# Three 66-column values matmuls into one sum, with the copy-out on ACT and the rounding of q, k and phi on DVE

## The chip, the cores and the metric

One core of a Trainium2 chip runs the whole program as one launch. The metric is the device time of that launch in microseconds (us), as the median of the runs shown. The engines are TensorE (PE, its weight loads PEld), VectorE (DVE), ScalarE (ACT), GpSimd (POOL) and SyncE (SP, which issues DMAs here).

## The reference, cut to what matters

Three layers follow each other: an attention with a compressive memory, a gated MLP over 2304 tokens, and a mixture of 8 experts. The change is in the attention alone, for B, H, S, D = 4, 8, 576, 64:

```python
scores = scale * np.matmul(q, k.transpose(0, 1, 3, 2))
scores = np.where(causal, -1000000000.0, scores)
scores = scores - scores.max(-1, keepdims=True)
a = np.exp(scores)
a /= a.sum(-1, keepdims=True) + 1e-09
local = np.matmul(a, v)
q_p = phi(q)
mem_ret = np.einsum('bhsd,bhde->bhse', q_p, M_prev)
mem_norm = np.einsum('bhsd,bhd->bhs', q_p, z_prev)[..., None] + 1e-06
mem_out = mem_ret / mem_norm
return (g * mem_out + (1 - g) * local).astype(np.float32)
```

with phi(x) = where(x > 0, x, exp(x) - 1) + 1 and one gate g per head.

## The kernel before

Precise products are made of two parts: an operand is rounded to a high part (type fp32r), the low part is the difference, and high times high, high times low and low times high are summed in PSUM. In `attention_program` (lines 44 to 525) the 32 heads go in 16 pairs. A head has 5 row tiles (four of 128 rows, one of 64), so there are 160 steps g = 5h + i. The order of each engine is written out by hand, and semaphores join the engines.

- **PE**, lines 370 to 376: in iteration g it runs `score_tile(g)`, `turn_probs(g - 2)` and `value_product(g - 4)`. A score tile i multiplies one block of stacked q with 128(i + 1) columns of stacked k, high and low, and adds the causal mask with a small matmul. `turn_probs` transposes the i + 1 blocks of probabilities (L342) into one of two PSUM buffers `turned`; it waits for the low part of two steps before. `value_product` (L346 to L367) writes into one of two PSUM buffers `heads_out`: one 130-column matmul for the memory (L356: both parts of M and z side by side), and for each of the i + 1 blocks of keys a 130-column matmul (L363: high probabilities times high and low values side by side) and a 66-column one (L365: low probabilities times high values). It begins with a wait for `o_ready` of the step two before.
- **ACT**, lines 426 to 440: `exponent(g)`, then `high_probs(g - 2)` (rounds the transposed probabilities), and in the first steps of a pair `scale_k`, `phi_negative` and `phi_exponent` of the next pair.
- **DVE**, lines 515 to 525: `row_max(g)`, `low_probs(g - 3)` (L488), `gather_out(g - 5)` (L497: adds the two halves of each 130-column sum of `heads_out` into `o_sb`, one of two buffers by head; for row tile 0 of a head it waits until POOL has read the head two before, `parts_done`), the `coefficients` (1 / denominator times gate) once a head, and `phi_sum` once a pair.
- **POOL**, lines 293 to 304: for each pair `split_qk` (rounds q and k, L239 and L241, and subtracts), `split_v` (which first waits until PE has finished the values of the pair before the last), `finish_head` of the even head (L280, L282, L285: reads `o_sb`, writes the output tile), `split_phi`, `split_gv` and `finish_head` of the odd head.
- **SP**, lines 197 to 217: stacks the parts of q, k and phi by DMA from SBUF to SBUF, loads the pair after, stores the finished pair.

Of the kernel before, what the change touches and what calls it, by code (L numbers as in the profile page):

```python
# [4 lines left out]
F32 = mybir.dt.float32  # L5
# [3 lines left out]
ALU = mybir.AluOpType  # L9
ACT = mybir.ActivationFunctionType  # L10
AX = mybir.AxisListType

P = 128
B, H, S, D = 4, 8, 576, 64
# [29 lines left out]
def attention_program(nc, sh, gv_chunks, q_pairs, k_pairs, v_pairs, mz_pairs, beta, rms_g, x_dram):  # L44
    NT = -(-S // P)
    FULL = S // P
# [3 lines left out]
    STEPS = NT * B * H  # L50
    DV = D + 1
    W = FULL * P + P
    SCORE_BANKS = ((0, 1, 2, 3, 0), (2, 3, 0, 1, 2))

    with ExitStack() as ctx:
# [6 lines left out]
        def sem(name):  # L62
            return ctx.enter_context(nc.semaphore(name))
# [46 lines left out]
        phi_ready = sem("phi_ready")  # L110
        split_chain = sem("split_chain")
        phi_high = sem("phi_high")
        qk_split = sem("qk_split")
# [22 lines left out]
        GV_FROM = 2  # L136
        PADS = 18

# [3 lines left out]
        def gv_chunk(n):  # L142
            return n - GV_FROM if 0 <= n - GV_FROM < NCHUNK else None
# [76 lines left out]
        def _(pool):  # L220
# [14 lines left out]
            def split_qk(n):  # L235
                pool.wait_ge(qk_loaded, 32 * (n + 1))
                if n > 0:
                    pool.wait_ge(qk_stacked, 16 * QK_STACKS * n)
                pool.tensor_copy(qH[:, :], q_raw[:, :]).then_inc(split_chain, 1)  # L239
                pool.wait_ge(k_scaled, n + 1)  # L240
                pool.tensor_copy(kH[:, :], k_raw[:, :]).then_inc(split_chain, 1)  # L241
                pool.wait_ge(split_chain, 7 * n + 1)
                pool.tensor_tensor(qL[:, :], q_raw[:, :], qH[:, :].bitcast(F32), ALU.subtract).then_inc(split_chain, 1)
                pool.wait_ge(split_chain, 7 * n + 2)
                pool.tensor_tensor(kL[:, :], k_raw[:, :], kH[:, :].bitcast(F32), ALU.subtract).then_inc(qk_split, 1)

            def split_v(n):
                pool.wait_ge(v_loaded, 32 * (n + 1))
                if n >= 2:
                    pool.wait_ge(pv_done, 2 * NT * (n - 1))  # L250
                vo, mo = v_hl[n % 2], mz_hl[n % 2]
                pool.tensor_copy(vo[:, :, :, 0, 0:D], v_raw[:, :, :, :]).then_inc(split_chain, 1)
                pool.tensor_copy(mo[:, :, 0, :], mz_raw[:, :, :]).then_inc(split_chain, 1)
                pool.wait_ge(split_chain, 7 * n + 5)
                pool.tensor_tensor(mo[:, :, 1, :], mz_raw[:, :, :], mo[:, :, 0, :].bitcast(F32), ALU.subtract
                                   ).then_inc(split_chain, 1)
                pool.tensor_tensor(vo[:, :, 0, 1, 0:D], v_raw[:, :, 0, :], vo[:, :, 0, 0, 0:D].bitcast(F32),
                                   ALU.subtract).then_inc(split_chain, 1)
                pool.wait_ge(split_chain, 7 * n + 7)
                pool.tensor_tensor(vo[:, :, 1, 1, 0:D], v_raw[:, :, 1, :], vo[:, :, 1, 0, 0:D].bitcast(F32),  # L260
                                   ALU.subtract).then_inc(v_split, 1)

            def split_phi(n):
                pool.wait_ge(phi_ready, n + 1)
                if n > 0:
                    pool.wait_ge(phi_stacked, 16 * PHI_STACKS * n)
                pool.tensor_copy(phiH[:, :], phi_e[:, :]).then_inc(phi_high, 1)
                pool.wait_ge(phi_high, n + 1)
                pool.tensor_tensor(phiL[:, :], phi_e[:, :], phiH[:, :].bitcast(F32), ALU.subtract
                                   ).then_inc(phi_split, 1)  # L270
# [21 lines left out]

            for n in range(-1, PAIRS + 1):
                if n + 1 < PAIRS:
                    split_qk(n + 1)
                    split_v(n + 1)
                if n >= 1:
                    finish_head(2 * n - 2)
                if n + 1 < PAIRS:
                    split_phi(n + 1)  # L300
                if gv_chunk(n) is not None:
                    split_gv(gv_chunk(n))
                if n >= 1:
                    finish_head(2 * n - 1)

        @block.tensor
        def _(pe):
# [38 lines left out]
            def value_product(g):  # L346
                h, i = g // NT, g % NT
                n, a = h // 2, h % 2
                rows = P if i < FULL else TAIL
                out = heads_out[g % 2]  # L350
                if a == 0 and i == 0:
                    pe.wait_ge(v_split, n + 1)
                    pe.wait_ge(phi_stacked, 16 * PHI_STACKS * (n + 1))
                if g >= 2:
                    pe.wait_ge(o_ready, g - 1)
                pe.matmul(out[:, 2 * DV:4 * DV], phi_st[n % 2][a][:, P * i:P * i + P],  # L356
                          mz_hl[n % 2][:, a, :, :].rearrange("p t c -> p (t c)"),
                          start=True, stop=True, skip_group_check=True)
                pe.wait_ge(low_done, g + 1)
                for j in range(i + 1):  # L360
                    part = slice(j * rows, j * rows + P)
                    values = v_hl[n % 2][:, j, a, :, :].rearrange("p t c -> p (t c)")
                    pe.matmul(out[:, 0:2 * DV], pTH[g % 2][:, part], values, start=False, stop=False,  # L363
                              skip_group_check=True)
                    last = pe.matmul(out[:, 0:DV + 1], pTL[g % 2][:, part], values[:, 0:DV + 1], start=False, stop=(j == i),  # L365
                                     skip_group_check=True)
                last.then_inc(pv_done, 1)  # L367
# [11 lines left out]
        def _(act):  # L379
# [38 lines left out]
            def high_gv(c):  # L418
                act.wait_ge(gv_loaded, 16 * (c + 1))
                act.activation(gvH[:, gv_part(c)], gv_raw[:, gv_part(c)], ACT.Copy).then_inc(gv_high, 1)  # L420

            act.wait_ge(pads_ready, PADS)
            scale_k(0)
            phi_negative(0)
            phi_exponent(0)
            for g in range(STEPS + 2):
                if g < STEPS:
                    exponent(g)
                if 0 <= g - 2 < STEPS:
                    high_probs(g - 2)  # L430
                n = g // (2 * NT)
                if n + 1 < PAIRS:
                    if g % (2 * NT) == 0:
                        scale_k(n + 1)
                    if g % (2 * NT) == 1:
                        phi_negative(n + 1)
                    if g % (2 * NT) == 2:
                        phi_exponent(n + 1)
                if g % (2 * NT) == 5 and gv_chunk(n) is not None:
                    high_gv(gv_chunk(n))  # L440

        @block.vector
        def _(dve):
            dve.memset(eps[:, 0:1], 1e-9).then_inc(gate_chain, 1)
            dve.memset(eps[:, 1:2], 1e-6).then_inc(gate_chain, 1)
            for i in range(2):
                dve.memset(o_sb[i][TAIL:P, FULL, :], 1.0).then_inc(pads_ready, 1)
                dve.memset(v_hl[i][:, :, :, 0, D].bitcast(F32), 1.0).then_inc(pads_ready, 1)
                dve.memset(v_hl[i][:, :, :, 1, D].bitcast(F32), 0.0).then_inc(pads_ready, 1)
                for a in range(2):  # L450
                    dve.memset(q_st[i][a][:, S:W].bitcast(F32), 0.0).then_inc(pads_ready, 1)
                    dve.memset(phi_st[i][a][:, S:W].bitcast(F32), 0.0).then_inc(pads_ready, 1)
# [37 lines left out]

            def gather_out(g):
                h, i = g // NT, g % NT
                rows = P if i < FULL else TAIL
                dve.wait_ge(pv_done, g + 1)
                if i == 0 and h >= 2:
                    dve.wait_ge(parts_done, 2 * (h - 1))
                dve.tensor_reduce(o_sb[h % 2][0:rows, i, :].rearrange("p (m c) -> p m c", m=2),  # L497
                                  heads_out[g % 2][0:rows, 0:4 * DV].rearrange("p (m t c) -> p m c t", m=2, t=2),
                                  AX.X, ALU.add).then_inc(o_ready, 1)

            def coefficients(h):
# [7 lines left out]
                if h >= 2:  # L509
                    dve.wait_ge(parts_done, 2 * (h - 1))  # L510
                dve.tensor_tensor(coef[a][:, :, :], rden[:, :, :], gates[:, h:h + 1, :].to_broadcast([P, NT, 2]),
                                  ALU.mult).then_inc(coef_ready, 1)

            phi_sum(0)
            for g in range(STEPS + 6):
                if g < STEPS:
                    row_max(g)
                if 0 <= g - 3 < STEPS:
                    low_probs(g - 3)
                if 0 <= g - 5 < STEPS:  # L520
                    gather_out(g - 5)
                if g >= 10 and g % NT == 0:
                    coefficients(g // NT - 2)
                if g % (2 * NT) == 4 and g // (2 * NT) + 1 < PAIRS:
                    phi_sum(g // (2 * NT) + 1)

# [1035 lines left out]
```

## Time and profile before

| what | us |
|---|---|
| median of 3 runs | 1464.2 (1457.93 to 1467.02) |
| the profiled execution's own time | 1462.1 |
| its span, first to last instruction | 1460.4 |
| PE's part in the attention, first to last matmul | 24.6 to 409.7 |
| busy over the span: PE, DVE, ACT, POOL | 1215.6, 847.5, 550.7, 581.4 |

The span begins with the attention, the gated MLP follows from about 418 us on, the experts end it. Times in the rows below are from the span's start. A matmul on fp32 data comes with a weight load of its own (PEld). The clock that PE is granted (PEclk) is a share of 2.4 GHz: 1.00 is 2.4 GHz, 0.50 is 1.2 GHz.

### The profile page before, as it was taken

The page shows a single profiled execution, that of the slowest core. Times are in us where ns is not written, and L with a number is a line of the kernel's source. Part 1 is how long each engine was busy: PE and PEld are TensorE (multiplying, and loading weights), DVE is VectorE, ACT ScalarE, POOL GpSimd, SP SyncE. Part 2 cuts the span into 40 slices and gives each one's busy share as a digit, 9 for nine tenths or more (in the row PEclk, how much of TensorE's full clock was granted, in tenths as well). Part 3 has the DMA queues.
Part 4 walks back from the last instruction along what each step waited for, and adds up shares of the span by engine and source line. Part 5 has one row for each costly group of instructions (what it writes and reads, how often), then busy time and mean ns, then how long its engine had stood idle before and what let it go on. Part 6 is the DMA issues. An engine that isn't in the chain of part 4 may idle for free. (4 is left out here: it accounts for less than half of the span.)

```text
span 1460.4 us, 21933 instructions
## 1 busy us (share of the span) xinstructions
PE 1215.6 (83%) x6132; PEld 1000.6 (69%) x6132; DVE 847.5 (58%) x1614; ACT 550.7 (38%) x1096; POOL 581.4 (40%) x611
## 2 busy tenths in 40 slices
PE   2998888888969999999999999557767777777775
PEld 2887777878858888888888888445555555555554
DVE  2465656665643234333333433268888888888985
ACT  2354545454431112111112111045545555554553
POOL 5467667676420000000000000045556655555663
PEclk9587878787879999999999999869999999999998
DMA  6757586766330000000000000340030614400400
GB/s 137 172 150 200 151 205 172 193 159 172 82 105 18 20 15 15 29 15 15 29 15 15 15 22 7 131 140 29 24 135 29 214 56 144 142 24 27 138 19 1
DMA packets 66939, 123.43 MB, mean 85 GB/s; under 512 B 9946, under 2 KB 21506, under 8 KB 66886
## 3 DMA queue, kind: packets, MB, share of 16 engines
q1 hardware_dynamic: 62278, 111.27, 26.7%
q0 software_dynamic: 4608, 11.51, 2.8%
q8 instruction: 26, 0.43, 0.1%
q14 instruction: 27, 0.22, 0.0%
HBM read 70.60 MB, written 16.23 MB: 59 GB/s over the span
## 5 line engine op out<-in xcount | busy, mean ns | idle before, releaser
L1450 DVE TENSOR_TENSOR wL<-w_sb,wH 128x512 fp32r<-128x512 f32 x250 | 278.1, 1143 | 29.0 <-ACT wH L1331 25.6
L1220 POOL TENSOR_TENSOR wL<-w_sb,wH 128x512 fp32r<-128x512 f32 x150 | 209.7, 1424 | 37.5 <-ACT wH L1331 37.1
L735 POOL DMA_INDIRECT idlist<-ids,pos x18 | 18.9, 1048 | 449.4 <-DVE pos L975 449.4
L1331 ACT ACTIVATE wH<-w_sb 128x512 fp32r x300 | 166.4, 619 | 37.1 <-issue 22.1
L920 DVE TENSOR_TENSOR gs<-pg,sig 128x512 f32<-128x512 f32 x54 | 37.3, 692 | 244.5 <-ACT sig L858 244.5
L1270 PE MATMUL ph<-wH,cxH 128*128 128x512 f32 x200 | 86.2, 431 | 74.3 <-DVE wL L1450 69.6
L363 PE MATMUL heads_out<-v_hl,pTH 128*128 128x130 f32 x480 | 148.0, 350 | 0.0
L1270 PE MATMUL pyc<-wH,hH 128*128 128x512 f32 x200 | 93.0, 465 | 55.9 <-DVE hL L1466 55.9
L365 PE MATMUL heads_out<-v_hl,pTL 128*128 128x66 f32 x480 | 134.1, 288 | 0.0
L858 ACT ACTIVATE sig<-pg 128x512 f32<-128x512 f32 x54 | 32.3, 598 | 248.8 <-PE pv L772 248.8
L365 PEld LDWEIGHTS heads_out<-v_hl,pTL 128*128 128x128 f32 x480 | 117.1, 244 | 0.0
L363 PEld LDWEIGHTS heads_out<-v_hl,pTH 128*128 128x128 f32 x480 | 116.9, 244 | 0.0
L403 ACT ACTIVATE probs<-scores,neg_max 128x128 f32<-128x128 f32 (+3 forms) x128 | 67.5, 527 | 108.3 <-DVE neg_max L475 108.0
L1270 PEld LDWEIGHTS ph<-wH,cxH 128*128 128x128 f32 x200 | 38.2, 191 | 101.8 <-DVE wL L1450 89.6
L342 PE MATMUL turned<-ident,probs 128*128 128x128 f32 (+1 forms) x480 | 91.9, 308 | 16.4 <-DVE pTL L488 15.4
L475 DVE TENSOR_REDUCE neg_max<-scores 128x1 f32<-128x128 f32 (+3 forms) x128 | 62.2, 486 | 71.7 <-PE scores L323 71.6
L1446 DVE CAST wH<-w_sb 128x512 fp32r x100 | 94.3, 943 | 0.0
L1270 PEld LDWEIGHTS pyc<-wH,hH 128*128 128x128 f32 x200 | 43.5, 218 | 69.3 <-DVE hL L1466 61.8
L769 PE MATMUL pg<-gvH,xH 128*128 128x512 f32 x216 | 89.4, 414 | 1.4 <-DVE xL L928 1.4
L416 ACT ACTIVATE pTH<-turned 128x128 fp32r<-128x128 f32 (+4 forms) x160 | 69.2, 433 | 56.7 <-PE heads_out L365 56.1
L790 PE MATMUL py<-woH,sH 128*128 128x512 f32 x216 | 87.5, 405 | 1.6 <-DVE sL L928 1.4
L497 DVE TENSOR_REDUCE o_sb<-heads_out 128x130 f32<-128x260 f32 (+1 forms) x160 | 66.7, 417 | 34.5 <-POOL x_sb L282 32.2
(188 smaller groups left out, 3159.9 us busy)
## 6 DMA issues: line engine op xcount, KB each, us to landing
w_sb<-w SPq DMA_DIRECT2D x64, 512.0 KB, 4.1
kH_st<-kH SPq DMA_DIRECT2D x64, 144.0 KB, 2.8
kL_st<-kL SPq DMA_DIRECT2D x64, 144.0 KB, 3.0
gv_raw<-gv_chunks SPq DMA_DIRECT2D x12, 512.0 KB, 5.2
v_raw<-v_pairs SPq DMA_DIRECT2D x16, 320.0 KB, 3.9
y_mid<-yr SPq DMA_DIRECT2D x18, 264.0 KB, 2.1
q_raw<-q_pairs SPq DMA_DIRECT2D x16, 288.0 KB, 3.7
k_raw<-k_pairs SPq DMA_DIRECT2D x16, 288.0 KB, 4.9
```

Of the source, the lines that this page charges most:

```text
L342: last = pe.transpose(turned[g % 2][:, j * rows:(j + 1) * rows], probs[g % 4][0:rows, j * P:(j + 1) * P], ident[0:rows, 0:rows])
L363: pe.matmul(out[:, 0:2 * DV], pTH[g % 2][:, part], values, start=False, stop=False, skip_group_check=True)
L365: last = pe.matmul(out[:, 0:DV + 1], pTL[g % 2][:, part], values[:, 0:DV + 1], start=False, stop=(j == i), skip_group_check=True)
L403: act.activation(probs[g % 4][:, 0:P * (i + 1)], scores[:, bank:bank + P * (i + 1)], ACT.Exp, bias=neg_max[:, g % 4:g % 4 + 1]).then_inc(e ...
L416: act.activation(pTH[g % 2][:, 0:w], turned[g % 2][:, 0:w], ACT.Copy).then_inc(high_done, 1)
L769: pe.matmul(pg[b][:, :], xH[:, k, :], w[:, 0, k, cols], start=start, stop=stop)
L790: pe.matmul(py[:, :], sH[:, k, :], woH[:, k, :], start=(k == 0), stop=False)
L1220: pool.tensor_tensor(wL[:, half, i, :], raw(slot, half, i), wH[:, half, i, :].bitcast(F32), ALU.subtract).then_inc(w_low_pool, 1)
L1270: pe.matmul(dst, high, wH[:, half, i, :], start=first, stop=False)
L1331: act.activation(wH[:, half, i, :], raw(slot, half, i), ACT.Copy).then_inc(w_high_act, 1)
L1446: dve.tensor_copy(wH[:, half, i, :], raw(slot, half, i)).then_inc(w_high_dve, 1)
L1450: dve.tensor_tensor(wL[:, half, i, :], raw(slot, half, i), wH[:, half, i, :].bitcast(F32), ALU.subtract).then_inc(w_low_dve, 1)
```

## The change

`value_product` no longer makes the high and low parts of the values side by side: all three products (high x high, high x low, low x high) go into the same 66 columns, so that the sum is complete in PSUM. The memory's matmul becomes two of 66 columns. `heads_out` then holds 132 finished columns, and ACT copies them (`copy_out`) at the head of its iteration, five steps behind; DVE's `gather_out` is gone. ACT's `high_probs` now stands before `exponent`. DVE takes over the rounding of q, k and phi from POOL. POOL finishes the even head first, and subtracts the values in one instruction.

```diff
-    DV = D + 1
+    DV = D + 2
...
-                pe.matmul(out[:, 2 * DV:4 * DV], phi_st[n % 2][a][:, P * i:P * i + P],
-                          mz_hl[n % 2][:, a, :, :].rearrange("p t c -> p (t c)"),
-                          start=True, stop=True, skip_group_check=True)
+                for part in range(2):
+                    pe.matmul(out[:, DV:2 * DV], phi_st[n % 2][a][:, P * i:P * i + P], mz_hl[n % 2][:, a, part, :],
+                              start=(part == 0), stop=(part == 1), skip_group_check=True)
                 pe.wait_ge(low_done, g + 1)
                 for j in range(i + 1):
                     part = slice(j * rows, j * rows + P)
-                    values = v_hl[n % 2][:, j, a, :, :].rearrange("p t c -> p (t c)")
-                    pe.matmul(out[:, 0:2 * DV], pTH[g % 2][:, part], values, start=False, stop=False,
-                              skip_group_check=True)
-                    last = pe.matmul(out[:, 0:DV + 1], pTL[g % 2][:, part], values[:, 0:DV + 1], start=False, stop=(j == i),
+                    vH, vL = (v_hl[n % 2][:, j, a, half, :] for half in range(2))
+                    pe.matmul(out[:, 0:DV], pTH[g % 2][:, part], vH, start=False, stop=False, skip_group_check=True)
+                    pe.matmul(out[:, 0:DV], pTH[g % 2][:, part], vL, start=False, stop=False, skip_group_check=True)
+                    last = pe.matmul(out[:, 0:DV], pTL[g % 2][:, part], vH, start=False, stop=(j == i),
                                      skip_group_check=True)
...
+            def copy_out(g):
+                h, i = g // NT, g % NT
+                rows = P if i < FULL else TAIL
+                act.wait_ge(pv_done, g + 1)
+                if i == 0 and h >= 2:
+                    act.wait_ge(parts_done, 2 * (h - 1))
+                act.activation(o_sb[h % 2][0:rows, i, :], heads_out[g % 2][0:rows, 0:2 * DV], ACT.Copy
+                               ).then_inc(o_ready, 1)
...
+            for g in range(STEPS + 5):
+                if 0 <= g - 5 < STEPS:
+                    copy_out(g - 5)
+                if 0 <= g - 2 < STEPS:
+                    high_probs(g - 2)
                 if g < STEPS:
                     exponent(g)
-                if 0 <= g - 2 < STEPS:
-                    high_probs(g - 2)
...
+            def high_q(n):
+                dve.wait_ge(qk_loaded, 32 * (n + 1))
+                if n > 0:
+                    dve.wait_ge(qk_stacked, 16 * QK_STACKS * n)
+                dve.tensor_copy(qH[:, :], q_raw[:, :]).then_inc(qk_high, 1)
...
+                n = g // (2 * NT) + 1
+                if n < PAIRS:
+                    if g % (2 * NT) == 0:
+                        high_q(n)
+                    if g % (2 * NT) == 1:
+                        high_k(n)
+                    if g % (2 * NT) == 3:
+                        phi_sum(n)
+                    if g % (2 * NT) == 4:
+                        high_phi(n)
```

On PE, around the values of row tile 0, between the last score tile of a head and the transposes of tile 3, the rows of the kernel before are:

```order
L332 MATMUL scores<-causal_bf,ident_bf 128x64
L342 MATMUL turned<-ident,probs 128x128 x3
L356 MATMUL heads_out<-mz_hl,phi_st 128x130
L363 MATMUL heads_out<-v_hl,pTH 128x130
L365 MATMUL heads_out<-v_hl,pTL 128x66
L321 MATMUL scores<-kH_st,q_st 128x128
L322 MATMUL scores<-kL_st,q_st 128x128
L323 MATMUL scores<-causal_bf,ident_bf 128x128
L342 MATMUL turned<-ident,probs 128x128 x4
```

In the changed kernel the same piece, with its own line numbers, is:

```order
L327 MATMUL scores<-causal_bf,ident_bf 128x64
L337 MATMUL turned<-ident,probs 128x128 x3
L352 MATMUL heads_out<-mz_hl,phi_st 128x66 x2
L358 MATMUL heads_out<-v_hl,pTH 128x66
L359 MATMUL heads_out<-v_hl,pTH 128x66
L360 MATMUL heads_out<-v_hl,pTL 128x66
L316 MATMUL scores<-kH_st,q_st 128x128
L317 MATMUL scores<-kL_st,q_st 128x128
L318 MATMUL scores<-causal_bf,ident_bf 128x128
L337 MATMUL turned<-ident,probs 128x128 x4
```

Nothing changed place on PE; the values of row tile 0 became five matmuls in place of three, and those of tile i became 2 + 3(i + 1) in place of 1 + 2(i + 1).

On POOL, one pair of heads of the kernel before, from the splitting of q and k on:

```order
L239 CAST qH<-q_raw 128x576
L241 CAST kH<-k_raw 128x576
L243 TENSOR_TENSOR qL<-q_raw,qH 128x576
L245 TENSOR_TENSOR kL<-k_raw,kH 128x576
L252 CAST v_hl<-v_raw 128x10x64
L253 CAST mz_hl<-mz_raw 128x2x65
L255 TENSOR_TENSOR mz_hl<-mz_raw,mz_hl 128x2x65
L257 TENSOR_TENSOR v_hl<-v_raw,v_hl 128x5x64
L260 TENSOR_TENSOR v_hl<-v_raw,v_hl 128x5x64
L280 TENSOR_TENSOR att_part<-o_sb,coef 128x320
L282 TENSOR_TENSOR x_sb<-o_sb,coef 128x5x64
L285 TENSOR_TENSOR x_sb<-x_sb,att_part 128x5x64
```

And the same stretch of POOL in the changed kernel:

```order
L275 TENSOR_TENSOR att_part<-o_sb,coef 128x320
L277 TENSOR_TENSOR x_sb<-o_sb,coef 128x5x64
L280 TENSOR_TENSOR x_sb<-x_sb,att_part 128x5x64
L240 TENSOR_TENSOR qL<-q_raw,qH 128x576
L242 TENSOR_TENSOR kL<-k_raw,kH 128x576
L249 CAST v_hl<-v_raw 128x10x64
L250 CAST mz_hl<-mz_raw 128x2x66
L252 TENSOR_TENSOR mz_hl<-mz_raw,mz_hl 128x2x66
L255 TENSOR_TENSOR v_hl<-v_raw,v_hl 128x10x64
```

The finishing of the even head (the first three rows) has moved ahead of all the splitting of the next pair, and the two casts of q and k are gone from POOL.

## Rows read from the trace of the kernel before

**Rows 1.** Windows; after the window its length, busy us (instructions), clock, DMA.
```profile
core 0: us, PE busy (x) PEld busy (x) DVE busy (x) ACT busy (x) POOL busy (x), PEclk, DMA share, GB/s
24.60:409.70 385.10, 338.71 (x2144) 303.06 (x2144) 231.69 (x587) 188.53 (x377) 247.53 (x270) 0.77 0.64 162
...
193.50:217.40 23.90, 20.67 (x136) 18.50 (x135) 14.59 (x38) 12.22 (x24) 16.87 (x18) 0.79 0.71 190
...
185.00:195.10 10.10, 9.58 (x45) 8.69 (x44) 4.96 (x13) 3.82 (x8) 6.28 (x6) 0.50 1.02 259
195.10:208.70 13.60, 10.89 (x92) 9.70 (x90) 9.42 (x26) 8.37 (x16) 10.45 (x13) 1.00 0.51 120
...
27.90:31.30 3.40, 1.74 (x14) 1.43 (x14) 1.64 (x3) 3.25 (x7) 3.17 (x4) 1.00 0.76 159
...
31.30:62.00 30.70, 30.70 (x144) 27.95 (x144) 15.02 (x38) 12.90 (x27) 13.61 (x17) 0.50 0.70 162
```

**Rows 2.** Waits up to 500 us: who waited for whom, total us, times, longest.
```profile
DVE o_sb L497 <- POOL x_sb L282: 32.2, 14, 2.4
...
PE heads_out L356 <- DVE o_sb L497: 30.0, 15, 2.2
...
PE turned L342 <- DVE pTL L488: 15.4, 44, 0.6
```

**Rows 3.** Timeline, all engines, the stall of one pair; start, length, instruction, idle before.
```profile
205.53 0.72 POOL L280 TENSOR_TENSOR att_part<-o_sb,coef 128x320 f32<-128x320 f32 x1
...
207.04 0.43 DVE L497 TENSOR_REDUCE o_sb<-heads_out 128x130 f32<-128x260 f32 x1 [2.36 <-POOL x_sb L282]
...
207.53 0.33 PE L356 MATMUL heads_out<-mz_hl,phi_st 128*128 128x130 f32 x1 [2.21 <-DVE o_sb L497]
```

**Rows 4.** Timeline of weight loads (PEld): first at 2.4 GHz, then at 1.2 GHz.
```profile
200.14 0.19 PEld L363 LDWEIGHTS heads_out<-v_hl,pTH 128*128 128x128 f32 x1
...
201.03 0.19 PEld L329 LDWEIGHTS scores<-kH_st,q_st 128*128 128x128 f32 x1
...
209.99 0.34 PEld L363 LDWEIGHTS heads_out<-v_hl,pTH 128*128 128x128 f32 x1
210.21 0.34 PEld L365 LDWEIGHTS heads_out<-v_hl,pTL 128*128 128x128 f32 x1
...
211.70 0.33 PEld L321 LDWEIGHTS scores<-kH_st,q_st 128*128 128x128 f32 x1
```

**Rows 5.** Timeline of PE at 1.2 GHz, one head, up to the clock's rise at 62.0.
```profile
45.08 0.88 PE L342 MATMUL turned<-ident,probs 128*128 128x128 f32 x3
...
54.18 0.46 PE L363 MATMUL heads_out<-v_hl,pTH 128*128 128x130 f32 x1
54.43 0.36 PE L365 MATMUL heads_out<-v_hl,pTL 128*128 128x66 f32 x1
54.60 0.77 PE L321 MATMUL scores<-kH_st,q_st 128*128 128x512 f32 x1
...
58.37 0.59 PE L329 MATMUL scores<-kH_st,q_st 128*128 128x288 f32 x1
...
59.56 0.88 PE L342 MATMUL turned<-ident,probs 128*128 128x128 f32 x3
...
61.33 0.94 PE L342 MATMUL turned<-ident,probs 128*128 128x128 f32 x4
```

**Rows 6.** Timeline of ACT and PE at the start of the attention.
```profile
28.05 0.68 ACT L385 ACTIVATE k_raw<-k_raw 128x576 f32<-128x576 f32 x1 [1.90 <-DMA k_raw<-k_pairs]
...
29.14 0.44 PE L342 MATMUL turned<-ident,probs 128*128 128x128 f32 x2 [1.05 <-ACT probs L403]
```

**Rows 7.** One line each of POOL and DVE: duration ns min/median/max.
```profile
L239 POOL CAST qH<-q_raw x16: 662/664/670, 4.6 to 357.9; 128x576 fp32r<-128x576 f32 x16
...
L1446 DVE CAST wH<-w_sb x100: 410/420/1522, 958.3 to 1448.2; 128x512 fp32r x100
...
L497 DVE TENSOR_REDUCE o_sb<-heads_out x160: 407/418/429, 33.4 to 409.8; 128x130 f32<-128x260 f32 x128, 64x130 f32<-64x260 f32 x32
```

More of the change, by code:

```diff
@@ L111, in attention_program @@
         split_chain = sem("split_chain")
+        qk_high = sem("qk_high")
         phi_high = sem("phi_high")
@@ L136, in attention_program @@
         GV_FROM = 2
-        PADS = 18
+        PADS = 20
         def gv_part(c):
@@ L235, in split_qk @@
             def split_qk(n):
-                pool.wait_ge(qk_loaded, 32 * (n + 1))
                 if n > 0:
                     pool.wait_ge(qk_stacked, 16 * QK_STACKS * n)
[L239 to L242, printed above, removed]
+                pool.wait_ge(qk_high, 2 * n + 1)
                 pool.tensor_tensor(qL[:, :], q_raw[:, :], qH[:, :].bitcast(F32), ALU.subtract).then_inc(split_chain, 1)
-                pool.wait_ge(split_chain, 7 * n + 2)
+                pool.wait_ge(qk_high, 2 * n + 2)
                 pool.tensor_tensor(kL[:, :], k_raw[:, :], kH[:, :].bitcast(F32), ALU.subtract).then_inc(qk_split, 1)
@@ L253, in split_v @@
                 pool.tensor_copy(mo[:, :, 0, :], mz_raw[:, :, :]).then_inc(split_chain, 1)
-                pool.wait_ge(split_chain, 7 * n + 5)
+                pool.wait_ge(split_chain, 4 * n + 3)
                 pool.tensor_tensor(mo[:, :, 1, :], mz_raw[:, :, :], mo[:, :, 0, :].bitcast(F32), ALU.subtract
                                    ).then_inc(split_chain, 1)
[L257 to L260, printed above, removed]
+                pool.wait_ge(split_chain, 4 * n + 4)
+                pool.tensor_tensor(vo[:, :, :, 1, 0:D].rearrange("p t a c -> p (t a) c"),
+                                   v_raw[:, :, :, :].rearrange("p t a c -> p (t a) c"),
+                                   vo[:, :, :, 0, 0:D].bitcast(F32).rearrange("p t a c -> p (t a) c"),
                                    ALU.subtract).then_inc(v_split, 1)
             def split_phi(n):
-                pool.wait_ge(phi_ready, n + 1)
                 if n > 0:
                     pool.wait_ge(phi_stacked, 16 * PHI_STACKS * n)
-                pool.tensor_copy(phiH[:, :], phi_e[:, :]).then_inc(phi_high, 1)
                 pool.wait_ge(phi_high, n + 1)
@@ L293, in _ @@
             for n in range(-1, PAIRS + 1):
+                if n >= 1:
+                    finish_head(2 * n - 2)
                 if n + 1 < PAIRS:
@@ L297, in _ @@
                 if n >= 1:
-                    finish_head(2 * n - 2)
+                    finish_head(2 * n - 1)
                 if n + 1 < PAIRS:
@@ L302, in _ @@
                     split_gv(gv_chunk(n))
-                if n >= 1:
-                    finish_head(2 * n - 1)
         @block.tensor
@@ L425, in _ @@
             phi_exponent(0)
-            for g in range(STEPS + 2):
+            for g in range(STEPS + 5):
[3 more added lines that the diff above has]
+                    high_probs(g - 2)
                 if g < STEPS:
                     exponent(g)
-                if 0 <= g - 2 < STEPS:
-                    high_probs(g - 2)
                 n = g // (2 * NT)
@@ L438, in _ @@
                         phi_exponent(n + 1)
-                if g % (2 * NT) == 5 and gv_chunk(n) is not None:
+                if g < STEPS and g % (2 * NT) == 5 and gv_chunk(n) is not None:
                     high_gv(gv_chunk(n))
@@ L447, in _ @@
                 dve.memset(o_sb[i][TAIL:P, FULL, :], 1.0).then_inc(pads_ready, 1)
+                dve.memset(v_hl[i][:, :, :, 0, D + 1].bitcast(F32), 0.0).then_inc(pads_ready, 1)
                 dve.memset(v_hl[i][:, :, :, 0, D].bitcast(F32), 1.0).then_inc(pads_ready, 1)
-                dve.memset(v_hl[i][:, :, :, 1, D].bitcast(F32), 0.0).then_inc(pads_ready, 1)
+                dve.memset(v_hl[i][:, :, :, 1, D:DV].bitcast(F32), 0.0).then_inc(pads_ready, 1)
                 for a in range(2):
@@ L489, in low_probs @@
                                   ALU.subtract).then_inc(low_done, 1)
[L491 to L499, printed above, removed]
             def coefficients(h):
@@ L512, in coefficients, with high_k, high_phi @@
                                   ALU.mult).then_inc(coef_ready, 1)
+            def high_q(n):
[3 more added lines that the diff above has]
+                dve.tensor_copy(qH[:, :], q_raw[:, :]).then_inc(qk_high, 1)
+            def high_k(n):
+                dve.wait_ge(k_scaled, n + 1)
+                dve.tensor_copy(kH[:, :], k_raw[:, :]).then_inc(qk_high, 1)
+            def high_phi(n):
+                dve.wait_ge(phi_ready, n + 1)
+                if n > 0:
+                    dve.wait_ge(phi_stacked, 16 * PHI_STACKS * n)
+                dve.tensor_copy(phiH[:, :], phi_e[:, :]).then_inc(phi_high, 1)
+            high_q(0)
+            high_k(0)
             phi_sum(0)
+            high_phi(0)
             for g in range(STEPS + 6):
@@ L519, in _ @@
                     low_probs(g - 3)
-                if 0 <= g - 5 < STEPS:
-                    gather_out(g - 5)
                 if g >= 10 and g % NT == 0:
                     coefficients(g // NT - 2)
-                if g % (2 * NT) == 4 and g // (2 * NT) + 1 < PAIRS:
-                    phi_sum(g // (2 * NT) + 1)
+                n = g // (2 * NT) + 1
[8 more added lines that the diff above has]
+                        high_phi(n)
 def gated_mlp_program(nc, sh, x_dram, w_out, w_router, w1, w2, y_dram, idlist_dram):
@@ L1541 @@
     vt[:, :, 0:S] = inputs["v"].reshape(pairs, 2, S, D)
-    mz = np.concatenate([inputs["M_prev"], inputs["z_prev"][..., None]], axis=3).reshape(pairs, 2, D, D + 1)
+    mz = np.zeros((pairs, 2, D, D + 2), np.float32)
+    mz[..., 0:D] = inputs["M_prev"].reshape(pairs, 2, D, D)
+    mz[..., D] = inputs["z_prev"].reshape(pairs, 2, D)
     arrays = {
```

## The prediction

> **What bounds the kernel now.** I read the windows first, stage by stage. The attention's PE part lasts 385.1 us, and PE is busy in 338.71 of them; the other engines and the DMAs (share 0.64) have room [rows 1]. So PE is the bound, but it isn't PE at one speed: a pair of heads takes 23.90 us, of which about 10.1 run at 0.50 (1.2 GHz) and about 13.6 at 1.00 (2.4 GHz) [rows 1]. The waits then name PE's largest stall: PE waits 30.0 us in 15 times for DVE's gather, which waits 32.2 us in 14 times for POOL [rows 2]. The timeline shows one of them: POOL reaches the even head only at 205.53, DVE may overwrite its buffer at 207.04, and PE has stood still for 2.21 us when it goes on at 207.53 [rows 3]. The granted clock falls about 1 us behind it and comes back about 10 us later: the stall costs 2.2 us a pair by itself and some 5 us through the clock.
>
> Last, what a small matmul costs. The weight loads of the values start at even distances, whatever the width of the matmul between them (130 or 66 columns): 200.14 to 201.03 is 8 loads, 0.111 us each, at 2.4 GHz, and 209.99 to 211.70 is 8 loads, 0.214 us each, at 1.2 GHz [rows 4]. The weight load is the price here, the columns hide under it.
>
> **The change part by part.**
>
> *PE, added.* Values of tile i: 1 + 2(i + 1) matmuls become 2 + 3(i + 1), so a head has 55 in place of 35, 20 more; 32 heads have 640 more. Each has a weight load: 20 x 0.111 = 2.2 us a head at 2.4 GHz, 20 x 0.214 = 4.3 us at 1.2 GHz. A train of nothing but 66-column matmuls isn't in the trace; the bounds are the two distances between starts at 1.2 GHz: 0.17 behind a 66-column matmul (54.43 to 54.60) and 0.25 behind a 130-column one (54.18 to 54.43) [rows 5]. I take 0.214, because the loads' own distances show no difference between the two.
>
> By the Trainium skill (TensorE: Matmul & The Clock Gate, "LDWEIGHTS (loading the stationary operand)") a load goes by the 128 columns of the weights, which is an estimate of 107 ns; the trace agrees at 2.4 GHz (0.111) and shows the double at 1.2 GHz. By the same page's "Back-to-back issue gap" for a matmul alone the price goes with the moving columns, 198 in place of 196 for a block, and the change would add nothing; rows 4 speak against that.
>
> *DVE.* 160 gathers of 0.418 us go [rows 7]. Three casts of 128x576 a pair come; POOL needed 0.664 each, and a DVE cast of similar size lasts 0.42 at best and 1.52 when it meets POOL's work [rows 7], so 0.5 to 1.7 each. That is 1.4 to 5.1 us added against 4.2 removed a pair; DVE is busy in 14.59 of 23.90 [rows 1], so PE hides either. High_q adds a wait for the load of q and k; behind it on DVE stand the coming maxima. In the steady state the load is long there; at the start it isn't (below).
>
> *ACT.* 160 copies of 132 columns, estimated at the DVE gather's 0.4 or less each, add up to 4 us a pair to 12.22 busy of 23.90 [rows 1]: hidden. Each copy waits for values that PE finished an iteration earlier; behind it wait the rounding and the exponent, whose readers stand one and two PE iterations later.
>
> *POOL.* Two casts (and the one of phi) leave it, 2 us of 16.87 a pair, and the even head is finished first instead of behind the splitting. Its `coefficients` are ready at the pair's first step, the copy that needs the buffer stands five steps later: the 2.2 us stall goes. What is late next are the waits of the transposes for DVE's low parts, 15.4 us in 44 times [rows 2].
>
> *SP.* Its order is the same; stacks start behind the same subtractions of POOL, some 2.3 us later in a pair behind the finished head, with most of a pair to spare.
>
> **The clock decides.** If the clock followed stalls alone, removing one would win. The rows say otherwise. From 31.3 to 62.0 PE was busy in 30.70 of 30.70 us and stayed at 0.50 [rows 1]. So a PE that never waits isn't enough here. It had fallen to that level behind the start, where PE was busy in only 1.74 of 3.40 us [rows 1]. What PE did before the rise at 62.0 was the densest piece of a head: the wide score matmuls from 58.37, the transposes from 59.56, the short values of tile 0 and the next scores, up to 61.33 [rows 5]. The same piece one head before (around 45.08) brought no rise [rows 5]: the kernel before is at the edge of it. The change puts 5 loads in place of 3 into the middle of that piece, 17 in place of 11 ahead of it and 8 in place of 5 behind. A piece that raised the clock only sometimes is drawn out by narrow matmuls and their loads, so I expect no rise at all once the clock is low.
>
> It will be low from the start. PE's first matmul comes as before; then ACT waits for the load of the next pair until 28.05 and PE stands 1.05 us for the exponent [rows 6]. In the changed kernel DVE's high_q(1) waits for that same load too, with the maximum of step 1 behind it, so this hole grows by about 1 us. After it the order is the steady one.
>
> *Sum for that case.* A head at 1.2 GHz without a wait is 59.56 - 45.08 = 14.48 us before [rows 5], and 14.48 + 20 x 0.214 = 18.76 after. 32 heads: 600 us. Waits at both ends, from the 1.66 us of the start [rows 1], about 1 more there and the end's drain: 4 us. The PE part is 604 in place of 385.1, which is +219. Against the profiled execution's 1462.1 that is 1681; the median is 2.1 higher, so 1682. With 0.17 a load 55 loads a head are 9.35 in place of 11.8: 77 us less, 1605; with 0.25 they are 13.75: 63 more, 1745.
>
> **The rivals.**
>
> *The clock stays at 2.4 GHz* (faster). The stall that precedes every fall is gone, and between 195.1 and 208.7 the clock held through small waits [rows 1]. A pair of before all at 2.4 GHz: 20.67 busy, of it 9.58 in the low stretch, which halves: 15.9. Plus 40 x 0.111 = 4.4 and 0.6 of small waits: 20.9 in place of 23.9. 16 x 3.0 = 48 less: 1414. Against it: the hole of the start, and the 30.7 us without a rise. By the Trainium skill (TensorE: Matmul & The Clock Gate, "Part 1: The HAM clock gate") sustained activity releases the throttle, so a PE that is kept busy would run at the upper level, which is this case; the row from 31.3 to 62.0 contradicts it for this stream of matmuls.
>
> *The clock goes on alternating as before* (slower). One rise and one fall a pair at the mean 0.79 of rows 1, with the stall replaced by other small ones: 20.9 / 0.79 = 26.5 a pair, 2.6 x 16 = 42 more: 1504. For it: 14 pairs alike before. Against it: rises came at the edge.
>
> *Long at 2.4 GHz, then low to the end.* At 20.9 and 37.5 us a pair, 13 pairs at the upper level would cancel out: no change, or anything between 1414 and 1682.
>
> **How the numbers follow.** Low for the whole attention 0.76 (its own range 1660 to 1705, with the loads' price as the spread), always at 2.4 GHz 0.10, alternating 0.08, mixtures 0.06, of which half within 1% of before or close to it. The range reaches from the alternating case to the likeliest one's top, 1495 to 1705, and leaves out the fast case and the dearest load. Faster by over 1% (about what a measurement of this kernel can tell from no change) 0.10, within 1% 0.03, slower by over 1% 0.87.
>
> **What would show it.** Right: the attention's PE part some 600 us long at 0.50 throughout, PE busy without a gap, loads 0.214 apart, and the waits of L497's successor for POOL gone. The forecast is wrong if the clock column shows 1.00 in the middle of the attention; the size is wrong if the loads of the 66-column matmuls stand at 0.17 or 0.25. If PE's part is short of 340 us, the fast rival holds.

## The result and the profile after

| kernel | median us | runs | ratio to before, 95% interval |
|---|---|---|---|
| before | 1465.6 | 4, 1457.9 to 1469.3 | |
| changed | 1676.4 | 4, 1672.2 to 1681.7 | 1.1448 [1.1388, 1.1507] |

The change makes the program 211 us slower. The profiled execution took 1672.2 us with a span of 1670.5; PE's part of the attention lies between 25.11 and 625.44, 600.3 us in place of 385.1. The page's first part and its clock row:

```profile
PE 1473.9 (88%) x6772; PEld 1252.6 (75%) x6772; DVE 843.1 (50%) x1504; ACT 569.4 (34%) x1256; POOL 543.2 (33%) x547
...
PEclk9999999999999998999999999997789999999998
```

The windows that answer to [rows 1], the whole attention first:

```profile
core 0: us, PE busy (x) PEld busy (x) DVE busy (x) ACT busy (x) POOL busy (x), PEclk, DMA share, GB/s
24.60:628.00 603.40, 598.06 (x2784) 555.92 (x2784) 223.77 (x476) 207.30 (x537) 212.40 (x213) 0.99 0.41 104
...
193.50:217.40 23.90, 23.90 (x111) 22.08 (x111) 8.56 (x19) 7.93 (x21) 5.19 (x5) 1.00 0.41 107
```

PE is busy without a gap, and yet in these 23.90 us it does 111 matmuls; before it did 136 and waited in between. **The clock column must be read with care here.** A trace holds the changes of the clock; ahead of the first one that it holds, the column says 1.00. In this trace the first is a rise at 616.8, so nearly the whole attention lies ahead of it, and its 1.00 is no reading. The rows on either side of the rise both say 1.00, yet the second does twice as many matmuls a us (32 in 3.30 us, against 79 in 16.70):

```profile
600.00:616.70 16.70, 16.70 (x79) 15.40 (x78) 4.00 (x9) 4.61 (x14) 1.54 (x3) 1.00 0.07 19
616.80:620.10 3.30, 3.30 (x32) 3.19 (x31) 1.56 (x5) 1.83 (x6) 2.21 (x3) 1.00 0.00 0
```

So the level is read from the distances of the weight loads, set beside those of [rows 4]:

```profile
111.16 0.33 PEld L358 LDWEIGHTS heads_out<-v_hl,pTH 128*128 128x128 f32 x1
111.37 0.33 PEld L359 LDWEIGHTS heads_out<-v_hl,pTH 128*128 128x128 f32 x1
111.58 0.33 PEld L360 LDWEIGHTS heads_out<-v_hl,pTL 128*128 128x128 f32 x1
...
112.44 0.33 PEld L316 LDWEIGHTS scores<-kH_st,q_st 128*128 128x128 f32 x1
```

Six loads start in 1.28 us, 0.213 apart, each 0.33 long: the 1.2 GHz rows of before. The median distance of the values' loads is 0.213 or 0.214 in every 20 us of the attention. Here are the starts of three heads:

```profile
112.51 0.56 PE L316 MATMUL scores<-kH_st,q_st 128*128 128x256 f32 x1
...
131.26 0.56 PE L316 MATMUL scores<-kH_st,q_st 128*128 128x256 f32 x1
...
150.01 0.56 PE L316 MATMUL scores<-kH_st,q_st 128*128 128x256 f32 x1
```

A head takes 18.75 us, and 32 of them are the attention. The waits of the stretch up to 700 us:

```profile
ACT pTH L411 <- PE heads_out L360: 384.0, 158, 4.1
POOL att_part L275 <- DVE coef L508: 257.2, 32, 17.3
DVE neg_max L482 <- PE scores L318: 253.4, 110, 10.9
```

The largest are waits of other engines, for PE or for something behind it. The wait of [rows 2], PE for the gather and the gather for POOL, is gone, and nothing was won by that.

### The profile page after: what moved, and what is told of

It is laid out like the page before. It is cut to its first block and busy times, and to the rows that moved or that the text cites. A ratio compares the mean times of both kernels' runs of the same rounds, so it can differ in the third digit from the quotient of the medians.

```text
span 1670.5 us, 23229 instructions
## 1 busy us (share of the span) xinstructions
PE 1473.9 (88%) x6772; PEld 1252.6 (75%) x6772; DVE 843.1 (50%) x1504; ACT 569.4 (34%) x1256; POOL 543.2 (33%) x547
## 5 line engine op out<-in xcount | busy, mean ns | idle before, releaser
L360 PE MATMUL heads_out<-v_hl,pTL 128*128 128x66 f32 x480 | 192.2, 400 | 0.0
L358 PE MATMUL heads_out<-v_hl,pTH 128*128 128x66 f32 x480 | 192.1, 400 | 0.0
L359 PE MATMUL heads_out<-v_hl,pTH 128*128 128x66 f32 x480 | 192.1, 400 | 0.0
L360 PEld LDWEIGHTS heads_out<-v_hl,pTL 128*128 128x128 f32 x480 | 159.1, 331 | 0.0
L358 PEld LDWEIGHTS heads_out<-v_hl,pTH 128*128 128x128 f32 x480 | 159.0, 331 | 0.0
L359 PEld LDWEIGHTS heads_out<-v_hl,pTH 128*128 128x128 f32 x480 | 159.0, 331 | 0.0
L337 PE MATMUL turned<-ident,probs 128*128 128x128 f32 (+1 forms) x480 | 121.3, 390 | 2.3 <-ACT probs L398 1.5
L275 POOL TENSOR_TENSOR att_part<-o_sb,coef 128x320 f32<-128x320 f32 x32 | 25.2, 789 | 257.2 <-DVE coef L508 257.2
L316 PE MATMUL scores<-kH_st,q_st 128*128 128x128 f32 (+3 forms) x128 | 78.6, 614 | 25.1 <-DMA kL_st<-kL 25.1
L352 PE MATMUL heads_out<-mz_hl,phi_st 128*128 128x66 f32 x320 | 98.6, 402 | 0.0
```

What stands on the lines that cost most here:

```text
L316: pe.matmul(out, qT, high[:, 0:cols], start=True, stop=False)
L337: last = pe.transpose(turned[g % 2][:, j * rows:(j + 1) * rows], probs[g % 4][0:rows, j * P:(j + 1) * P], ident[0:rows, 0:rows])
L352: pe.matmul(out[:, DV:2 * DV], phi_st[n % 2][a][:, P * i:P * i + P], mz_hl[n % 2][:, a, part, :], start=(part == 0), stop=(part == 1), ski ...
L358: pe.matmul(out[:, 0:DV], pTH[g % 2][:, part], vH, start=False, stop=False, skip_group_check=True)
L359: pe.matmul(out[:, 0:DV], pTH[g % 2][:, part], vL, start=False, stop=False, skip_group_check=True)
L360: last = pe.matmul(out[:, 0:DV], pTL[g % 2][:, part], vH, start=False, stop=(j == i), skip_group_check=True)
```

## Experiments

Each was run beside the kernel before on the same chip, 4 runs each and 10 of e6. The ratios are to those runs of before, with medians of 1462.1 us (e1 to e4), 1459.5 (e5 to e7) and 1461.8 (e8, e9).

| kernel | median us | ratio, 95% interval |
|---|---|---|
| e1: before, POOL's even head first | 1425.0 | 0.9749 [0.9702, 0.9797] |
| e2: changed, but POOL's order and casts of before | 1676.8 | 1.1473 [1.1431, 1.1515] |
| e3: changed, two of three values matmuls 132 wide | 1679.8 | 1.1478 [1.1432, 1.1525] |
| e4: changed, without high x low | 1491.3 | 1.0221 [1.0175, 1.0267] |
| e7: changed, all three 198 wide | 1416.1 | 0.9695 [0.9657, 0.9734] |
| e6: before, low matmul 130 wide | 1457.2 | 0.9973 [0.9947, 0.9998] |
| e5: e1 and e6 together | 1430.2 | 0.9793 [0.9736, 0.9849] |
| e9: before, both values matmuls 260 wide | 1424.7 | 0.9745 [0.9714, 0.9777] |
| e8: e9 and e1 together | 1388.1 | 0.9491 [0.9457, 0.9525] |

**e1: POOL's new order alone, on the kernel before.**

```diff
+                if n >= 1:
+                    finish_head(2 * n - 2)
                 if n + 1 < PAIRS:
                     split_qk(n + 1)
...
-                    finish_head(2 * n - 2)
+                    finish_head(2 * n - 1)
...
-                if n >= 1:
-                    finish_head(2 * n - 1)
```

> The kernel before with POOL's new order alone: the even head is finished ahead of the splitting; wide values matmuls, gather and casts stay. Theory (the clock decides, and it was PE's stall that made it fall once a pair): no fall once it has risen at about 62 us; a pair needs some 16.5 us in place of 23.9, 14 pairs, 1350 to 1370 us. Rival (the stall costs only itself, the clock goes on alternating): 14 x 2.2 = 31 us less, about 1434 us.

The stall is gone, and the kernel is 2.5% faster, by 37 us where the rival said 31. But the clock still falls once in nearly every pair. The waits up to 400 us (the last line is what is left of the stall), and one pair in windows:

```profile
PE scores L321 <- DMA kL_st<-kL: 27.8, 3, 24.4
...
PE turned L342 <- DVE pTL L488: 13.8, 38, 0.7
...
PE heads_out L356 <- DVE o_sb L497: 0.5, 1, 0.5
```

```profile
128.09:141.75 13.66, 12.61 (x104) 11.19 (x103) 11.70 (x30) 9.64 (x20) 11.96 (x15) 1.00 0.69 180
141.75:148.57 6.82, 6.82 (x33) 6.18 (x32) 2.99 (x8) 2.47 (x6) 4.82 (x4) 0.50 0.96 240
148.57:162.23 13.66, 12.60 (x104) 11.17 (x103) 11.68 (x30) 9.75 (x20) 11.99 (x15) 1.00 0.74 184
```

Here a pair takes 20.48 us in place of 23.90, and the low stretch is 6.82 in place of 10.1. It isn't so to the end: from 326.5 to 367.0 the clock is low throughout.

```profile
326.50:367.00 40.50, 40.41 (x186) 36.72 (x187) 20.04 (x51) 13.66 (x28) 9.32 (x12) 0.50 0.25 61
```

The clock also falls where PE stands for only 1.05 of 13.66 us, so the theory that the stall alone brings a fall is wrong. What does bring it isn't shown.

**e2: the matmuls and ACT's copy alone.** The changed kernel with POOL's order of before and with the rounding of q, k and phi back on POOL.

```diff
+                pool.tensor_copy(qH[:, :], q_raw[:, :]).then_inc(qk_high, 1)
...
+                pool.tensor_copy(kH[:, :], k_raw[:, :]).then_inc(qk_high, 1)
...
-            high_q(0)
-            high_k(0)
```

> The three 66-column matmuls and ACT's copy alone, on POOL's order of before and with q, k and phi rounded on POOL. Theory (the narrow stream alone keeps PE at 1.2 GHz): 1665 to 1690 us, weight loads 0.214 us apart throughout, the attention's PE part 595 to 605 us. Rival (the low clock comes from the longer hole at the start, which DVE's rounding of q made): the clock rises, about 1500 us.

Its time is the changed kernel's, within the intervals, and PE's part is 600.8 us, both as the theory said. The matmuls, with ACT's copy and ACT's new order, make the whole loss; POOL's order and the moved casts are worth nothing while PE runs at 1.2 GHz. PE's rows at the start:

```profile
28.92 0.69 PE L343 MATMUL turned<-ident,probs 128*128 128x128 f32 x2 [0.30 <-ACT probs L404]
29.26 0.59 PE L330 MATMUL scores<-kH_st,q_st 128*128 128x288 f32 x1
```

The hole is 0.30 us, smaller than the 1.05 of [rows 6], and the attention stays at 1.2 GHz all the same. So no larger hole is needed for a low clock.

**e3: wider, by a little.** Two of the three values matmuls read the high and low parts side by side (132 columns, half of them unread).

```diff
...
-                    pe.matmul(out[:, 0:DV], pTH[g % 2][:, part], vH, ...
+                    pe.matmul(out[:, 0:2 * DV], pTH[g % 2][:, part], both, ...
...
-                    last = pe.matmul(out[:, 0:DV], pTL[g % 2][:, part], vH, ...
+                    last = pe.matmul(out[:, 0:2 * DV], pTL[g % 2][:, part], both, ...
```

> The changed kernel with the same number and order of matmuls, but two of the three values matmuls of a block are 132 columns wide in place of 66; the further columns go to a part of the buffer that nobody reads. Theory (the weight load hides the columns, and the wide stream lets the clock rise): matmuls cost no more each, the clock rises in the first pairs, 1405 to 1440 us. Rival (the 640 further loads themselves keep the clock low): 1.2 GHz to the end, about 1676 us.

The theory misses: no change, and the loads still 0.21 apart.

```profile
99.95 0.33 PEld L359 LDWEIGHTS heads_out<-v_hl,pTH 128*128 128x128 f32 x1
100.16 0.33 PEld L360 LDWEIGHTS heads_out<-v_hl,pTH 128*128 128x128 f32 x1
```

That left two readings open: the number of loads, or matmuls that were still too narrow. e4 and e7 take them apart. In e3, as in e7, the memory's sum also moves to other columns of the buffer and ACT's copy reads two separate pieces; e3 shows that this alone doesn't lift the clock.

**e4: fewer loads, as narrow as ever.** The product high x low goes, a head has 40 loads in place of 55.

```diff
-                    pe.matmul(out[:, 0:DV], pTH[g % 2][:, part], vL, ...
```

> The changed kernel without the product of high probabilities and low values: two 66-column matmuls a block, 40 loads a head in place of 55 (35 before the change). That product is left out of the result. Theory (narrow matmuls keep the clock low): a head of 14.48 + 5 x 0.214 = 15.55 us at 1.2 GHz, 32 of them, about 1577 us, although there is less to compute than in the kernel before. Rival (the number of loads decides): 40 is near 35, the clock rises, 1400 to 1440 us.

The time lies between theory and rival, and both miss. The clock rises four times, the first time at 127.9, and four stretches of the windows show what the level is worth:

```profile
97.00:127.90 30.90, 30.90 (x146) 28.29 (x144) 13.04 (x31) 13.09 (x34) 14.52 (x14) 1.00 0.53 135
127.90:158.60 30.70, 28.75 (x243) 25.89 (x241) 20.88 (x52) 21.64 (x58) 23.36 (x23) 1.00 0.74 186
158.60:278.10 119.50, 118.97 (x552) 109.19 (x552) 51.60 (x115) 50.79 (x131) 55.16 (x53) 0.50 0.60 154
278.10:308.80 30.70, 29.83 (x253) 27.01 (x252) 24.65 (x55) 23.25 (x61) 25.63 (x26) 1.00 0.67 174
```

The 1.00 of the first window again lies ahead of the first recorded change; its 146 matmuls give it away beside the 243 of the next one. One fall, at 158.6, comes while PE stands in a wait that the change brought:

```profile
157.26 0.79 DVE L514 CAST qH<-q_raw 128x576 fp32r<-128x576 f32 x1 [1.95 <-DMA k_raw<-k_pairs]
...
159.13 0.45 PE L337 MATMUL turned<-ident,probs 128*128 128x128 f32 x1 [1.77 <-DVE pTL L494]
```

DVE's rounding of q waits for the load of the next pair, and PE waits behind it. In the 4 us ahead of the falls at 308.8 and 363.4 PE had stood for no more than 0.51 us, so that wait isn't needed for a fall. A kernel that leaves a third of the products out is slower than before by 2.2%, but it still has 5 loads a head more, which at 0.111 to 0.214 each are 18 to 34 of the 29 us. The level shows in the rows: 253 matmuls in 30.70 us at 2.4 GHz, 552 in 119.50 at 1.2. So with the width kept, fewer matmuls with their loads let the clock rise for part of the time.

**e7: the same 55 loads, 198 columns each.** The values are read three times over by a broadcast; the copies are not read.

```diff
...
-                    vH, vL = (v_hl[n % 2][:, j, a, half, :] for half in range(2))
+                    vH, vL = (v_hl[n % 2][:, j, a, half:half + 1, :].to_broadcast([P, 3, DV]) for half in range(2))
-                    pe.matmul(out[:, 0:DV], pTH[g % 2][:, part], vH, ...
+                    pe.matmul(out[:, 0:3 * DV], pTH[g % 2][:, part], vH, ...
...
```

> The changed kernel with the same matmuls in the same order and as many weight loads, all three values matmuls of a block 198 columns wide (the 66 columns of values three times over; the copies go to a part of the buffer that nobody reads). E3 widened two of three to 132 and stayed low. Theory (the load hides the columns, and a stream that is wide enough lets the clock rise): a matmul costs no more than 0.214 or 0.111 us, the clock rises within the first pairs, 1400 to 1440 us. Rival (55 loads a head keep the clock low whatever their width): 1.2 GHz to the end, about 1677 us.

This is the run that decides, and the theory holds. The loads and the order on each engine are the same, the values have three times the columns, and the time is 260 us less than the changed kernel's. The clock rises at 44.1 and holds to the end of the attention:

```profile
44.00:368.40 324.40, 317.50 (x2708) 293.19 (x2707) 196.78 (x459) 199.97 (x519) 210.75 (x206) 1.00 0.71 181
193.50:217.40 23.90, 23.70 (x206) 21.95 (x205) 15.87 (x38) 15.67 (x40) 16.80 (x17) 1.00 0.82 215
```

```profile
199.87 0.19 PEld L359 LDWEIGHTS heads_out<-v_hl,pTH 128*128 128x128 f32 x1
199.98 0.19 PEld L360 LDWEIGHTS heads_out<-v_hl,pTL 128*128 128x128 f32 x1
200.09 0.19 PEld L358 LDWEIGHTS heads_out<-v_hl,pTH 128*128 128x128 f32 x1
```

In the same 23.90 us PE does 206 matmuls where the changed kernel did 111. The loads stand 0.11 apart behind 198 columns, as behind 66 and 130 in [rows 4]: the added columns are free. Here the 1.00 is a real one, since the distances say the same. What e7 doesn't separate is the number of columns from the way they are read: e7, e8 and e9 repeat the same values by a broadcast, e3, e5 and e6 do not. A run with 198 different columns is missing.

**e6 and e5: the low matmul of before 130 wide**, alone and with e1 (high and low values side by side for the low probabilities too; low x low is added).

```diff
-                    last = pe.matmul(out[:, 0:DV + 1], pTL[g % 2][:, part], values[:, 0:DV + 1], ...
+                    last = pe.matmul(out[:, 0:2 * DV], pTL[g % 2][:, part], values, ...
```

> The kernel before with the low probabilities' matmul 130 columns wide in place of 66, as its neighbour is (it then adds low times low as well); loads, order, gather and POOL's order as before. Theory: the same price a matmul, the stall stays, but the clock comes back sooner behind each, 1.7 to 3.4 us a pair for 15 pairs, 1410 to 1440 us. Rival (width doesn't matter): 1462 us.

> The kernel before with both: POOL finishes the even head first, and the low probabilities' matmul is 130 columns wide (low times low added). Theory: no long stall and an earlier rise, so nearly all of the attention at 2.4 GHz, 16.5 to 18 us a pair, 1350 to 1380 us. Rival (width doesn't matter): 1425 us as with POOL's order alone.

Both theories miss, and the times are near the rivals' (1457 for 1462, 1430 for 1425): e6 is within 0.3% of before, e5 within 0.5% of e1. From the first recorded rise on, the mean clock (the number behind POOL's) stays where it was, 0.76 in e6 against 0.77 in [rows 1], and 0.78 in e1 and in e5. The rows of e6, e1 and e5:

```profile
34.00:409.00 375.00, 331.51 (x2097) 297.85 (x2096) 226.68 (x576) 183.92 (x366) 240.84 (x266) 0.76 0.64 163
...
29.10:372.60 343.50, 325.28 (x2129) 292.36 (x2127) 231.28 (x583) 186.25 (x373) 243.76 (x268) 0.78 0.70 178
...
29.10:372.60 343.50, 323.14 (x2098) 289.80 (x2099) 226.76 (x574) 185.99 (x372) 240.65 (x266) 0.78 0.70 178
```

**e9 and e8: both values matmuls of before 260 wide** (130 columns twice by a broadcast, the copies unread; low x low is added), with POOL's old order (e9) and with the even head first (e8). The memory's sum moves ahead of the values in the buffer, and the gates and the small constants change places with it.

```diff
-                    values = v_hl[n % 2][:, j, a, :, :].rearrange("p t c -> p (t c)")
-                    pe.matmul(out[:, 0:2 * DV], pTH[g % 2][:, part], values, ...
+                    values = v_hl[n % 2][:, j, a:a + 1, :, :].rearrange("p o t c -> p o (t c)").to_broadcast([P, 2, 2 * DV])
+                    pe.matmul(out[:, 2 * DV:6 * DV], pTH[g % 2][:, part], values, ...
...
```

> The kernel before with POOL's old order and both values matmuls 260 columns wide, as in e8. Theory: PE's stall of 2.2 us a pair stays, but the wide stream lifts the clock again at once, or keeps it from falling: 18.5 to 20 us a pair, 1375 to 1400 us. Rival (the stall alone decides when the clock falls and for how long): about 1460 us as before.

> The kernel before (35 weight loads a head) with POOL's even head first, and both values matmuls of a block 260 columns wide: the 130 columns of high and low values twice over, the second copy unread (low times low is added). Theory: the width costs next to nothing under the load, the clock rises early and holds, a pair needs 16.5 to 17.5 us, 1345 to 1375 us, faster than both kernels. Rival (the DMAs, 15.4 us of work a pair in the trace of before, become the bound, or the small waits of the transposes still pull the clock down): 1395 to 1425 us.

e9 keeps the stall and still gains 2.5%: the clock still falls once a pair, but is mostly back after 3.41 us in place of some 10. Its wait, and one fall in windows:

```profile
PE heads_out L356 <- DVE o_sb L497: 31.3, 15, 2.2
```

```profile
193.50:210.56 17.06, 14.44 (x117) 12.84 (x116) 10.87 (x28) 10.73 (x21) 12.52 (x16) 1.00 0.68 181
210.56:213.97 3.41, 3.07 (x13) 2.77 (x14) 2.88 (x8) 0.91 (x2) 3.33 (x4) 0.50 0.96 206
213.97:218.00 4.03, 4.03 (x34) 3.69 (x33) 2.41 (x7) 1.93 (x4) 3.95 (x5) 1.00 0.97 269
```

e8 has the wide matmuls and no stall, and is the fastest of all, 5.1% below before. Its windows and a wait:

```profile
90.90:343.50 252.60, 223.68 (x1742) 197.27 (x1741) 190.05 (x482) 149.66 (x301) 203.19 (x221) 1.00 0.77 196
```

```profile
PE scores L321 <- DMA kL_st<-kL: 38.9, 14, 24.8
```

The clock holds for 252.6 us, while PE is busy in only 89% of them. So waits of this size don't bring a fall by themselves: in e1 the clock fell with no wait over 0.56 us in that pair's upper stretch, in e8 it held through longer ones. What comes late now are the stacks of k: beside the 24.8 us of the program's start, 13 waits of about 1 us, 14.1 in all. That is about the 13 us by which e8 ended above the 1345 to 1375 of its theory, though no run takes these waits away. Its time beside the sum of the two parts: e1 gains 37 us and e9 37, e8 gains 74.

## Why the prediction was right, and where it wasn't

**The time and its main term.** Forecast 1682, measured 1676.4. The term that carries it, a head of 14.48 us plus 20 loads at 0.214, 18.76, was measured at 18.75 (112.51 to 150.01 is two heads). The bounds 0.17 and 0.25 weren't needed. PE's part was 600.3 against 604: the waits at both ends were taken as 4 us and come to about nil in the sum, since 32 x 18.75 is 600.0. The rest of the program was 5.6 us shorter than before (1045.1 behind PE's part against 1050.7), which the sum took as unchanged; its cause wasn't looked for. These two make the 9 us between 1681 and the profiled execution's 1672.2.

**Where the 215 us of PE's part come from.** 640 loads at 0.214 are 137. The rest is a gain that was lost: at 14.48 a head the work of before would be 463 us at 1.2 GHz, and it ran in 385.1, since the clock was up for part of it. 463 - 385 is 78, and 137 + 78 is 215. At 2.4 GHz the same 640 loads would cost 71 us, and e7 shows that the kernel pays for them there and is still 3% faster than before. So of the 215 us, 71 are the loads as such, and the other 144 come from the level at which everything runs, net of the waits of before that are gone.

**The clock stays low: right, and e7 ties it to the values matmuls.** It stays low until 616.8, some 9 us before the attention's end. In e7 the values matmuls are wider, by columns that nobody reads, and the clock goes up. The prediction drew the low clock from the row of 30.70 busy us at 0.50 in [rows 1], and the changed kernel shows the same for nearly 600. By the Trainium skill (TensorE: Matmul & The Clock Gate, "Part 1: The HAM clock gate") sustained activity releases the throttle. The trace doesn't agree for this stream: PE is busy in 23.90 of 23.90 us at load distances of 0.213, and the measurement decides.

**How it said so: partly wrong.** The prediction put the weight on the loads drawn into the dense piece of a head ("drawn out by narrow matmuls and their loads"). e7 keeps each of these loads and rises, so 55 loads a head don't hold the clock down by themselves. e4 keeps the width, drops 15 loads, and is at 2.4 GHz for part of the time, so their number counts too as long as they are narrow. The right time doesn't vouch for this step: it needed only that the clock stays low, for whatever reason.

**Low from the start: right, for a wrong reason.** The step said that the hole grows by about 1 us because DVE's rounding of q waits for a load. DVE did wait 2.60 us, but the hole grew by 0.5, from 1.05 to 1.53:

```profile
28.82 0.46 DVE L515 CAST qH<-q_raw 128x576 fp32r<-128x576 f32 x1 [2.60 <-DMA k_raw<-k_pairs]
...
30.18 0.69 PE L337 MATMUL turned<-ident,probs 128*128 128x128 f32 x2 [1.53 <-ACT probs L398]
```

And e2, with a hole of 0.30, stays low too. What failed is the step's cause, and that the clock was low from the start was luck as far as this step goes. Why the rise at 27.9 of before doesn't come in e2, where the same score matmuls run up to there, stays open.

**The stall and the clock.** "Some 5 us through the clock" were put down to the stall of [rows 3]. e1 takes the stall away and the clock falls on, for 6.82 us a pair and later for longer, so the stall isn't the whole cause; what else brings a fall isn't shown. What a fall costs depends on how long the clock stays down, and with the stall left in place that was 10.1 us in before and 3.41 in e9, whose values matmuls are wider.

**The hidden edits: right.** DVE's casts last 0.45, 1.49 and 1.58 us (medians), 3.5 a pair in the forecast 1.4 to 5.1; ACT's copies 0.28 each, under the 0.4. PE, busy in 598.06 of 603.40 us, hides all of them, and e2 shows the moved casts and POOL's order to be worth nothing; ACT's copy was not tested by itself. That holds at 1.2 GHz. The prediction's "in the steady state the load is long there" did not hold in e4, at 2.4 GHz: the rounding waited 1.95 us for the load at 157.26, and the wait reached PE.

**The sign that misled.** The prediction called itself wrong "if the clock column shows 1.00 in the middle of the attention". It does show that, for the reason given with the result; the sign was badly chosen, and the distance of the loads, which it also named, is the one that tells.

**The rivals.** Always at 2.4 GHz, 1414 by the prediction: the changed kernel is far from it, but e7 is that case made real from 44.1 on, at 1416. Alternating, 1504: e4 does so at 1491, with less work.

## What to carry to other kernels

Here a matmul of 66 columns costs its weight load, and so does one of 198, so the columns between are free. Taking columns away and adding matmuls lost twice, by the loads and by the clock. Read PE's level from the distance of equal instructions, not from its busy share: PE can be busy all the time and at half its speed. Before a narrow stream is made denser, try it wider: reading the same values twice by a broadcast gave 2.5% here, and 5.1% with a stall removed. How wide is wide enough isn't known from these runs; 132 columns in two of three matmuls were not.

## What was not expected of the hardware

- Useless columns make the kernel faster: e7 differs from the changed kernel by columns that nobody reads, and takes 1416 in place of 1676 us.
- A 198-column matmul stands no further from the next than a 66-column one, 0.11 us at 2.4 GHz, in these runs, where each has a load of its own.
- Widening less, or only some of the matmuls, does nothing to speak of (e3, e5, e6). What exactly lets the clock rise isn't settled by these runs: more columns and repeated reads of the same ones came together in each run that gained by it.
- Two gains from different edits (e1 and e9, 37 us each) add up in full in e8, though the stacks of k begin to come late at that pace.
